# A fused gated scan and two MLPs on one core: coefficient load, root, negations and one step's order moved

### What does this kernel compute?

```python
# h_t = f_t * h_(t-1) + (1 - f_t) * x_t,  6080 steps, 256 channels
f = lower_bound + (1.0 - lower_bound) / (1.0 + np.exp(-f_logit))
for t in range(S):
    h = f[:, t] * h + (1.0 - f[:, t]) * x[:, t]
    y[:, t] = h
# first MLP, 256 -> 2048 -> 256, a rational activation
h = y @ w_in
P = a[0] + a[1]*h + a[2]*h**2 + a[3]*h**3
Q = 1.0 + abs(b[0])*abs(h) + abs(b[1])*h**2
z = (P / (Q + 1e-6)) @ w_out
# second MLP, 256 -> 2048 -> 256, squared relu
out = (np.maximum(z @ w_in2, 0.0)**2) @ w_out2
```

### Which lines change?

The coefficients (4 KB) are loaded by GpSimd's queue instead of ScalarE's. The first half piece of w_in goes in SyncE's queue, ahead of the gates of tile 1, instead of third in ScalarE's. All three rounds of the root and its end run on VectorE ahead of the first scan. TensorE runs 14 unread matmuls instead of 17. The remainders of pieces 4, 6, 7, 8 and 2, negated in steps 4 to 8, are negated in steps 5 to 9, and that of piece 9 in step 10 instead of 9. In step 10 the up product of MLP 2 for group 1 comes before the up product of MLP 1 for group 11.

```diff
-AHEAD = 17
+AHEAD = 14
...
-        ADD_STEP = {0: 2, 1: 3, 4: 4, 6: 5, 7: 6, 8: 7, 2: 8, 9: 9, 10: 11, 11: 12, 3: 12, 12: 13, 13: 13, 14: 14, 15: 15, 5: 16}
+        ADD_STEP = {0: 2, 1: 3, 4: 5, 6: 6, 7: 7, 8: 8, 2: 9, 9: 10, 10: 11, 11: 12, 3: 12, 12: 13, 13: 13, 14: 14, 15: 15, 5: 16}
...
             gate_in(sp, 0, 0)
             x0_in(sp, 0)
+            load_half(sp, 0)
             for k in range(KD):
                 gate_in(sp, 1, k)
             load_half(sp, 1)
...
                 if n == STEPS + 2:
-                    order = ((up2, 0), (down1, STEPS), (up1, n + 1), (up2, 1))
+                    order = ((up2, 0), (down1, STEPS), (up2, 1), (up1, n + 1))
...
             gate_in(act, 0, 1)
-            act.dma_start(coef[:, 0:8], coefs).then_inc(coef_in, 16)
             x0_in(act, 1)
-            load_half(act, 0)
...
             root_begin()
-            root_round(0)
+            for i in range(ROOT_ROUNDS):
+                root_round(i)
+            root_end()
             for k in range(KD):
                 scan(0, k)
             keep_state(0)
...
-            for i in range(1, ROOT_ROUNDS):
-                root_round(i)
-            root_end()
             for k in range(KD):
                 scan(1, k)
...
+            pool.dma_start(coef[:, 0:8], coefs).then_inc(coef_in, 16)
             for n in range(GROUPS):
                 if n == 0:
                     pool.wait_ge(lin_done, 1)
```

### Where does the old version spend its time?

How to read it: one execution, slowest core, us unless ns; L and a number is a source line. 1 busy time by engine, 2 the same in 40 slices (tenths; PEclk the granted TensorE clock), 3 DMA queues, 4 the chain that set the end, 5 groups by cost and what they waited for, 6 DMA issues and landing times.

```text
span 1067.4 us, 12097 instructions
## 1 busy us (share of the span) xinstructions
PE 1056.3 (99%) x4553; PEld 855.8 (80%) x4553; DVE 941.7 (88%) x801; ACT 883.2 (83%) x890; POOL 257.5 (24%) x131
## 2 busy tenths in 40 slices
PE   8999999999999999999999999999999999999998
PEld 4558888888888888888888888888888888888887
DVE  7997999999999999999999999999999999887822
ACT  7999998888879788888878887978878887878664
POOL 1763422121212122121212122221212121221100
PEclk9999999999999999999999999999999999999999
DMA  9884730010010010000001001000000000000000
GB/s 309 175 171 91 136 60 18 10 30 20 11 30 20 1 23 29 9 20 20 21 10 30 21 8 32 21 1 20 20 21 20 20 21 0 1 21 1 1 20 20
DMA packets 26506, 40.43 MB, mean 38 GB/s; under 512 B 1616, under 2 KB 13136, under 8 KB 26448
## 3 DMA queue, kind: packets, MB, share of 16 engines
q0 software_dynamic: 12800, 16.78, 8.0%
q1 hardware_dynamic: 12944, 22.15, 6.5%
q10 hardware_dynamic: 704, 0.73, 0.2%
HBM read 33.43 MB, written 6.23 MB: 37 GB/s over the span
## 4 chain that ended last, share of the span: by engine, by line
PE 87%; DVE 5%; ACT 4%; issue 2%; DMA 1%; POOL 1%; ACTq 0%; DVEq 0%; POOLq 0%
PE h L308 43%; PE y L308 40%; PE y L362 3%; PE y L392 1%; DMA win_raw<-moe_w_in_dram 1%; POOL relu_sb L877 1%; DVE lin_sb L759 1%; ACT r_sb L605 1%; DVE q_sb L738 1%; DVE p_sb L775 0%; DVE p_sb L764 0%; DVE q_sb L773 0%; DVE g_hi L771 0%; DVE p_sb L747 0%; ACT q_sb L574 0%
## 5 line engine op out<-in xcount | busy, mean ns | idle before, releaser
L895 POOL TENSOR_TENSOR g_lo<-relu_sb,g_hi 128x1024 fp32r<-128x1024 f32 (+1 forms) x85 | 203.6, 2395 | 693.3 <-ACT q_sb L574 667.4
L308 PE MATMUL h<-x_hi,win_hi 128*128 128x512 f32 (+1 forms) x732 | 284.9, 389 | 0.8 <-issue 0.3
L308 PE MATMUL h<-x_lo,win_hi 128*128 128x512 f32 (+1 forms) x732 | 284.1, 388 | 0.0
L308 PE MATMUL h<-x_hi,win_lo 128*128 128x512 f32 (+1 forms) x732 | 284.1, 388 | 0.0
L308 PE MATMUL y<-g_hi,wout_hi 128*128 128x512 f32 (+1 forms) x684 | 266.0, 389 | 0.4 <-DVE g_lo L777 0.4
L308 PE MATMUL y<-g_hi,wout_lo 128*128 128x512 f32 (+1 forms) x684 | 265.4, 388 | 0.0
L308 PE MATMUL y<-g_lo,wout_hi 128*128 128x512 f32 (+1 forms) x684 | 265.4, 388 | 0.0
L548 ACT ACTIVATE relu_sb<-h 128x1024 f32<-128x1024 f32 (+1 forms) x96 | 97.8, 1019 | 150.8 <-PE h L308 134.9
L759 DVE TENSOR_TENSOR lin_sb<-lin_sb,h 128x1024 f32<-128x1024 f32 x86 | 104.9, 1220 | 67.5 <-ACT q_sb L574 67.5
L308 PEld LDWEIGHTS h<-x_hi,win_hi 128*128 128x128 f32 x732 | 137.3, 188 | 32.0 <-issue 2.4
L308 PEld LDWEIGHTS h<-x_hi,win_lo 128*128 128x128 f32 x732 | 137.4, 188 | 27.8
(11 more groups left out here) (110 smaller groups left out, 1178.0 us busy)
## 6 DMA issues: line engine op xcount, KB each, us to landing
gate_sb<-f_logit_dram SPq DMA_DIRECT2D x20, 256.0 KB, 2.6
hid_sb<-x_dram SPq DMA_DIRECT2D x10, 512.0 KB, 3.7
out_dram<-y_sb SPq DMA_DIRECT2D x10, 512.0 KB, 2.8
win_hi<-moe_w_in_dram POOLq DMA_DIRECT2D x8, 512.0 KB, 5.4
win_lo<-moe_w_in_dram POOLq DMA_DIRECT2D x8, 512.0 KB, 7.5
wout_hi<-moe_w_out_dram POOLq DMA_DIRECT2D x8, 512.0 KB, 4.3
wout_lo<-moe_w_out_dram POOLq DMA_DIRECT2D x8, 512.0 KB, 7.3
wout_raw<-moe_w_out_dram SPq DMA_DIRECT2D x4, 512.0 KB, 10.3
```

What stands on the lines that cost most here:

```text
L308: last = nc.tensor.matmul(dst, w[wi], m[mi], start=start and i == 0, stop=stop and i == 2)
L895: nc.gpsimd.tensor_tensor(lo, act2, hi.bitcast(F32), ALU.subtract).then_inc(g2lo_pool, 1)
```

### How fast was the old version?

| | before |
|---|---|
| time, median of 3 | 1069.64 us (1069.09 to 1069.97) |
| time of the profiled execution | 1069.31 us |
| its span | 1067.4 us |
| PE busy | 1056.3 us (99%) |
| DVE / ACT / POOL busy | 941.7 / 883.2 / 257.5 us |
| granted TensorE clock | 1.0 of full speed in every slice |
| PE busy in 0 to 9.5 us / 9.5 to 26.5 | 7.02 / 15.30 us |
| PE busy in 26.5 to 61 us / 61 to 78 / 78 to 93 | 33.00 / 15.67 / 15.00 us |
| PE busy in 130 to 1000 us | 869.50 us |
| scan of the second half of tile 0 (DVE) | 8.71 to 9.86 us |
| rounds 2 and 3 of the root with its end (DVE) | 10.11 to 11.16 us |

### What happened to the run time?

Run time stayed within half a per cent, up by 0.21%.

| | before | after |
|---|---|---|
| median | 1069.34 us (12 executions, 1068.84 to 1069.97) | 1071.81 us (12 executions, 1070.24 to 1073.44) |
| ratio | 1 | 1.0021, 95% interval 1.0013 to 1.0029 |
| profiled execution / its span | 1069.31 / 1067.4 us | 1070.26 / 1068.2 us |
| mean granted TensorE clock in it | 1.000 | 1.000 |

The change made the kernel 0.2% slower. The 12 times of the changed kernel stand in two heaps: 3 executions with a mean granted clock of 1.000 took 1070.24 to 1070.31 us, 9 with 0.997 or 0.998 took 1071.62 to 1073.44 us (median 1071.84). The profile is one of the first heap. So it shows the first part of the loss, 1070.26 - 1069.34 = 0.9 us, and not the second, 1071.81 - 1070.26 = 1.55 us.

The account below looks back on a forecast made before the run. From about 26.5 us on, TensorE was taken to bound the kernel, so only its head waits could be won: 1069.64 - 1.2 (start) - 0.9 (negation) + 0.3 (step 10) = about 1067.8 us, range 1066.9 to 1069.3.

Parts of the forecast that it names:

- The coefficients by GpSimd's queue at about 4.2 us: Head: coefficients, which arrived at 5.28 us by ScalarE's queue, were expected at about 4.2 by GpSimd's.
- The rest of the root adds some 1.0 us, which cancels that gain: Head, VectorE: the root's remainder ahead of the scan cancels the coefficients' gain, so the scan still ends near 8.1 us.
- The half piece lands near 7, TensorE starts at about 8.3, 1.2 us earlier: Head: TensorE's 1.06 us wait for the piece landing at 9.5 shrinks; the first product starts 1.2 us earlier.
- The negation taken out of step 4 removes 0.9 us: Step 4: the negation (1.04 us, 0.94 net) delays ScalarE's chain into TensorE's step 8 wait; moving it saves about 0.9.
- Step 10's order costs 0.1 to 0.3 us: Step 10: the swap holds ScalarE's group 11 work until about 81.0 us; 0.1 to 0.3 us returns as TensorE waits.

### Why was the prediction wrong?

Forecast were 1067.8 us, some 1.8 less than before; the kernel took 1071.81, 2.5 more than the 1069.34 measured beside it. **The main cause of the loss is TensorE's clock at the start, which the forecast did not price: with 14 unread matmuls instead of 17 ahead of the first product, the clock falls to half in most executions while TensorE is at its first products (1.55 us).** The rest is the new order of step 10 (1.0 us) and a start that came later instead of earlier. The largest error of the forecast's sum is that start: -1.2 us were forecast, +0.57 came. Even the three executions at full clock, 1070.24 to 1070.31 us, lie above the forecast's range (up to 1069.3).

- **The clock (+1.55 us in the median, not in the forecast).** The forecast let the unread matmuls ahead of the first product go from 17 to 14 and gave this no term in its sum. The changed kernel had a mean granted clock of 0.997 or 0.998 in 9 of 12 executions, and 1070.26 us against 1071.84 is the difference between its two kinds. With 20 matmuls and nothing else changed, 10 of 10 were at 1.000 and the median was 1070.17; with 20 and step 10's old order the clock still fell in 2 of 10. The kernel before with 14 in place of 17 alone went from 1069.32 to 1070.86, with 7 of 10 at 0.998, against 3 of 31 with its 17. A profile that was taken in such an execution (the changed kernel with step 10's old order) shows a granted clock of 0.72 from 10 to 12 us and 0.50 from 12 to 14, right behind the idle time ahead of the first product, and 4.94 us for the 8 matmuls that otherwise take 3.38. The Trainium skill, in "TensorE: Matmul & The Clock Gate", Part 1, says that the slow clock is the default and that activity releases it. The traces agree: the unread matmuls start 0.43 us apart at first and, in six of the eight profiles of these kernels, 0.23 apart later, and behind the fall the clock is back at 1.00 by 16 us. The length of the idle time alone does not decide: the clock fell behind 2.38 and 1.87 us of it and stayed up over 3.46. In the two profiled falls the clock had risen only as the 14 matmuls were ending; in the profile with 3.46 us it had risen at about 4.9 and several matmuls followed. That this is the cause fits all eight profiles and is not tested.
- **"The coefficients by GpSimd's queue at about 4.2 us".** This step failed, and in its sign. They were used at 6.01 us, 0.73 later than by ScalarE's queue (5.28). With step 10's old order and the root put back, ScalarE's queue made it 5.41 instead of 5.93 and the kernel 0.61 us faster. In the changed kernel GpSimd issued it as its first transfer at 1.28, only 0.08 us later than ScalarE had, and the issue took 0.73 us instead of 0.45. The Trainium skill, in "DMA: Bandwidth & Descriptors", Specifications, gives about 1 us to the first byte by GpSimd's path and about 0.6 by ScalarE's or SyncE's. The sign agrees, and the measured 0.52 and 0.73 us are somewhat more than the 0.4 between those figures.
- **"The rest of the root adds some 1.0 us, which cancels that gain".** The size was right: the scan's first operation began at 8.03, 0.99 after the gate was ready at 7.04. But there was no gain to cancel. With the root put back (in the kernel with the old order and 18 to 20 unread matmuls) TensorE started at 8.96 instead of 10.0 and the kernel was 0.64 us faster, less than 1.0 since VectorE's scans of tile 1 then hold the first group.
- **"The half piece lands near 7, TensorE starts at about 8.3, 1.2 us earlier", and all of it carries to the end.** The piece was no longer waited for, which was right. The start was 9.99, 0.46 later than before. With root and coefficients put back it was 8.44, so the half piece opens the start that was forecast, and two other parts of the change spent it. But the carrying through failed too: of those 1.09 us only 0.59 reached the first down product (25.95 against 26.54), as VectorE, with tile 1's scans and the root still ahead, turned to the first group at 15.27 without an idle time. The 1.2 us were worth about 0.6.
- **"The negation taken out of step 4 removes 0.9 us".** This held: the first down product was 0.57 us later than before and that of step 8 was 0.35 earlier, 0.92 us won between.
- **"Step 10's order costs 0.1 to 0.3 us".** This term was mis-sized: it costs 1.0 us (1070.17 against 1069.17 with the old order, both with 20 unread matmuls). The forecast had ScalarE's wait for the up product of group 11 end at 81.0, as TensorE was to be 2.1 us ahead; it was 0.36 ahead, and the wait ended at 82.70. And the forecast set the lag that this gives VectorE against the slack at one product (at 101.57, for a numerator ready at 100.10). That product did not wait, it came at 101.14. The place that counted is the next one where TensorE depends on VectorE's chain, the remainder of tile 2's x. That was ready at 132.80 in the trace before and used at 132.85. With no slack there, VectorE's 0.73 us of lag, on top of what was left of TensorE's lead, became a wait of 0.93 us, and TensorE went on 0.73 later than before.

The sum nearly closes. At a clock of 1.000: +0.57 (head) - 0.92 (negation) + 1.0 (order) = +0.65, measured +0.9 (1070.26 against 1069.34); with 1.55 for the clock +2.2 of the measured 2.47 us. The 0.25 left over has no cause shown; the spans of the two profiled executions differ by 0.8 us (1068.2 against 1067.4).

### What carries over to other kernels?

Matmuls that nobody reads, run while the first data is on its way, are part of the timing: when the first product is moved or their number is cut, look at the granted clock of many executions and not at one profile, as the median can be that of the kind with the lower clock while the profile shows the other. In a profile, look at how far apart the matmuls start. Before a swap on the bounding engine is called cheap, follow the engine that it delays to every later place where the bounding engine needs it, and take the smallest slack, not the nearest. Work that fits beside a transfer is free only while the transfer comes last; as soon as the transfer is made faster, each microsecond in front of the scan counts. And an earlier start is worth only what the next engine in the chain lets through: here 0.59 of 1.09 us.

### What did the runs show of the hardware that was not expected?

- The clock fell after the idle time had ended, in the middle of dense work: in the profile with step 10's old order and 14 unread matmuls the stretch from 8 to 10 us, all idle, is still at 1.00, and that from 12 to 14, all busy, at 0.50.
- The moment at which the clock first rises differs between executions: by the distance of the unread matmuls' starts (0.43 us, then 0.23) and their durations (0.63 us, then 0.39) it lay between about 4.4 and 7.6 us in the eight profiles, whose unread matmuls all began at 1.46. Two profiles of one and the same head, 14 unread matmuls, took 5.07 and 6.24 us for them.
- The same program comes out either way on the same chip: 14 unread matmuls gave 9 of 12, 7 of 10 and 7 of 10 executions at about 0.998, 17 gave 3 of 31 and 2 of 19, 20 gave 0 of 10 and, in a kernel otherwise alike but for step 10's order, 2 of 10. In the kernel with 16 that started at 8.44 us, 3 of 10 showed 0.998, but these took only 0.3 to 0.5 us more than the median of 1067.92.
- A 4 KB load by GpSimd's queue, the first in that queue, was used 4.7 us after its issue (1.28 to 6.01), and by ScalarE's queue 4.1 us after it (1.20 to 5.28), though in the second case ScalarE's own 224 KB gate load went ahead of it.
